# First steps of attention and of the first expert reordered in a one-core attention + gated MLP + expert kernel

## The edit

Eight edits, none of which alters the arithmetic:

- Loads: SP waits for the second head's keys to land before it issues the loads of the next pair and the first values, and for its queries before the loads after those.
- Weights of the first projection (`proj_w`): two of the first head's five places, filled by VectorE before, are filled by GpSimd, with a semaphore of their own. The second head's have one too.
- `project_first(1, 2)` and `(1, 3)` write the banks `ps_o` and `ps_p` and no longer the `ps_t` banks, and wait for the thresholds that read those banks. `turn` of the first step waits for four thresholds and no longer for eight.
- `keep_warm` (transposes of the identity that nobody reads): 40 for 36 at the start, and 5 new ones ahead of step 0.
- `own_queries(1)` on ScalarE comes before step 0, not after step 2's exponential.
- On VectorE the first denominators come after the maximum of step 3, not before it.
- The early rows' last two transposes come ahead of `ranks` of the last tile. The late rows' sums are written bank by bank (the order of the matmuls is as before).
- In the first `up` the first halves of two blocks (f = 0 and 2) are made before the wait for the second bank's high part.

```diff
-        first_proj_banks = (ps_o, ps_p, ps_t[0], ps_t[1])
+        first_proj_banks = ((ps_o, ps_p, ps_t[0], ps_t[1]), (ps_o, ps_p, ps_o, ps_p))
@@ SP
+            sp.wait_ge(first_in[2 + KEYS], 32)
             load_qk(1, 1)
             load_v(0, 0)
+            sp.wait_ge(first_in[2 + QUERIES], 32)
             load_qk(2, 0)
             load_v(1, 1)
@@ GpSimd
             pool.wait_ge(proj_split, 3)
+            pool.wait_ge(prefilled, 1)
+            other, cols = lanes(1), slice(0, 2 * NB)
+            nc.gpsimd.tensor_scalar(proj_w[other, 0, QUERIES, 0, cols], proj_l[other, QUERIES].bitcast(F32), SCALE, 1.0,
+                                    ALU.mult, ALU.mult)
+            nc.gpsimd.tensor_scalar(proj_w[other, 0, QUERIES, 1, cols], proj_h[other, QUERIES].bitcast(F32), SCALE, 1.0,
+                                    ALU.mult, ALU.mult).then_inc(proj_places, 1)
...
-            op.then_inc(proj_ready, 1)
+            op.then_inc(proj_ready_second, 1)
@@ TensorE, project_first
                 if r == 0:
                     pe.wait_ge(first_low, max(1, m))
+                    if m == 2:
+                        pe.wait_ge(proj_places, 1)
                 else:
                     pe.wait_ge(second_low, 2 + 2 * w)
-                    pe.wait_ge(bits_ready, m + 1)
-                    pe.wait_ge(proj_ready, 2)
+                    pe.wait_ge(bits_ready, m + 1 if m < 2 else m + 3)
+                    pe.wait_ge(proj_ready_second, 1)
...
-                    mm = nc.tensor.matmul(first_proj_banks[m][0:D, 0:G], ...
+                    mm = nc.tensor.matmul(first_proj_banks[r][m][0:D, 0:G], ...
@@ TensorE, turn
                         pe.wait_ge(first_norm, 1)
-                        pe.wait_ge(bits_ready, bits_done(0))
+                        pe.wait_ge(bits_ready, 4)
@@ TensorE, start
-            keep_warm(ps_t[1][:, 0:P128], 36)
+            keep_warm(ps_t[1][:, 0:P128], 40)
             pe.wait_ge(proj_ready, 1)
             pe.wait_ge(cleared, 2)
             for m in range(3):
                 project_first(0, m)
+            keep_warm(ps_s[1][:, 1, 0:P128], 5)
             period(0, 0, before=False)
@@ TensorE, late rows
-            def add_late(i):
+            def add_late(i, b):
...
-                for c in range(C):
+                for c in range(b * C // 2, (b + 1) * C // 2):
...
-            turn_early(2, 6)
+            turn_early(2, 8)
             ranks(NT - 1)
-            turn_early(6, 8)
-            for i in range(LATE):
-                add_late(i)
+            add_late(0, 0)
+            add_late(0, 1)
+            add_late(1, 0)
+            add_late(1, 1)
@@ TensorE, up
+                def place(f):
+                    b, i = divmod(f, CF // HB)
+                    return hid_banks[b][:, i * ROWS:(i + 1) * ROWS]
+
+                def highs(f, chunks):
+                    for c in chunks:
+                        for t, a_ in enumerate((w1_h, w1_l)):
+                            nc.tensor.matmul(place(f), a_[:, side, c, f * P128:(f + 1) * P128], high[:, c, :],
+                                             start=(c == 0 and t == 0), stop=False)
+
+                def lows(f):
+                    for c in range(C):
+                        mm = nc.tensor.matmul(place(f), w1_h[:, side, c, f * P128:(f + 1) * P128], low[:, c, :],
+                                              start=False, stop=(c == C - 1))
+                    return mm
+
+                ahead = range(0, C // 2)
+                if s_ == 0:
+                    highs(0, ahead)
+                    highs(CF // HB, ahead)
+                    pe.wait_ge(rowsT_high, 2)
                 for b in range(HB):
                     wait(pe, hidT_low, HB * (s_ - 1) + b + 1)
                     for i in range(CF // HB):
...
+                        f = CF // HB * b + i
+                        highs(f, range(C // 2 if s_ == 0 and b < 2 and i == 0 else 0, C))
                         if f == 0:
                             pe.wait_ge(rowsT_low, 2 * s_ + 2)
...
+                        mm = lows(f)
                     mm.then_inc(hid_made, 1)
@@ ScalarE
-                        if j == 2:
-                            own_queries(1)
...
             first_highs(QUERIES, 1)
+            own_queries(1)
             period(0, 0, before=False)
@@ VectorE
-                    if isinstance(P, int) and P == 0 and j == 3:
-                        denoms(0, 0)
                     if s:
                         maxes(P, j)
-                    if s and j > 0 and j % 3 == 0 and not (isinstance(P, int) and P == 0 and j == 3):
+                    if s and j > 0 and j % 3 == 0:
                         denoms(P, j // 3 - 1)
...
             nc.vector.tensor_scalar(proj_w[other, 0, KEYS, 0, cols], proj_l[other, KEYS].bitcast(F32), 1.0 / SCALE,
-                                    None, ALU.mult)
-            nc.vector.tensor_scalar(proj_w[other, 0, QUERIES, 0, cols], proj_l[other, QUERIES].bitcast(F32), SCALE,
-                                    None, ALU.mult)
-            op = nc.vector.tensor_scalar(proj_w[other, 0, QUERIES, 1, cols], proj_h[other, QUERIES].bitcast(F32),
-                                         SCALE, None, ALU.mult)
-            op.then_inc(proj_ready, 1)
+                                    None, ALU.mult).then_inc(proj_ready, 1)
```

More of the change, by code:

```diff
@@ L285, in build @@
         ps_p = psum("ps_p", [P128, 512], F32)
-        names = ("first_low q_own proj_in const_set ident_ready proj_split proj_ready prefilled "
+        names = ("first_low proj_places q_own proj_in const_set ident_ready proj_split proj_ready proj_ready_second prefilled "
                  "cleared blocks_set blocks_ready scales_ready first_high second_low ahead_high q_scaled qk_high qk_low v_split proj_made bits_ready scores_ready max_done "
@@ L297, in build @@
         sems = {n: sem(n) for n in names}
-        (first_low, q_own, proj_in, const_set, ident_ready, proj_split, proj_ready, prefilled,
+        (first_low, proj_places, q_own, proj_in, const_set, ident_ready, proj_split, proj_ready, proj_ready_second, prefilled,
          cleared, blocks_set, blocks_ready, scales_ready, first_high, second_low, ahead_high, q_scaled, qk_high, qk_low, v_split, proj_made, bits_ready, scores_ready, max_done,
@@ L910, in project_first @@
                 for n, of in enumerate(((k_a, k_b), (q_b, q_a))[w]):
-                    mm = nc.tensor.matmul(first_proj_banks[m][0:D, 0:G], proj_w[:, r, w, n, :], of[0][:, r, cols],
+                    mm = nc.tensor.matmul(first_proj_banks[r][m][0:D, 0:G], proj_w[:, r, w, n, :], of[0][:, r, cols],
                                           start=(n == 0), stop=(n == 1))
@@ L1225, in up @@
                     for i in range(CF // HB):
[L1226 to L1232, removed]
+                        f = CF // HB * b + i
+                        highs(f, range(C // 2 if s_ == 0 and b < 2 and i == 0 else 0, C))
                         if f == 0:
                             pe.wait_ge(rowsT_low, 2 * s_ + 2)
-                        for c in range(C):
-                            mm = nc.tensor.matmul(hid_banks[b][:, i * ROWS:(i + 1) * ROWS], w1_h[:, side, c, f:f + P128],
-                                                  low[:, c, :], start=False, stop=(c == C - 1))
+                        mm = lows(f)
                     mm.then_inc(hid_made, 1)
@@ L1576, in bits_first @@
                 bits(4 * r + m + 1, bits_ready, (k_b, q_b)[w][0][place_, r, half * G:(half + 1) * G],
-                     first_proj_banks[m][rows, 0:G], w, (k_thr, q_thr)[w][rows, :])
+                     first_proj_banks[r][m][rows, 0:G], w, (k_thr, q_thr)[w][rows, :])
             def maxes(P, j):
```

## What the kernel has to compute

```python
q_bits = (einsum('bhsd,dk->bhsk', q, proj) > 0);  k_bits likewise
mask   = bucket(q)[:, :, :, None] == bucket(k)[:, :, None, :]
scores = where(mask, scale * q @ k.T, -1e9)
attn   = softmax(scores);  x = attn @ v             # rows b*s, columns h*d
xn = x / rms(x) * rms_g
x  = (silu(xn @ w_gate) * (xn @ w_val)) @ w_out
e_idx = argmax(x @ gate);  factor = softmax_top(x) * sigmoid(x @ output_gate)[e_idx]
for e in range(8):                                  # rows whose e_idx is e
    out[rows] = factor[rows] * (relu(x[rows] @ w1[e]) @ w2[e])
```

## The kernel as it stood

| | |
|---|---|
| median of 3 runs | 759.52 us (759.28 to 759.74) |
| profiled execution, time | 760.22 us |
| its span | 758.5 us |
| PE busy | 742.8 us (98%) |
| PE weight load busy | 678.7 us (89%) |
| DVE busy | 477.7 us (63%) |
| ACT busy | 376.4 us (50%) |
| POOL busy | 300.9 us (40%) |
| mean granted TensorE clock | 0.996 of full |
| chain of waits, by engine | PE 87%, DVE 9%, issue 2%, POOL 1%, ACT 1% |
| DMA | 98.33 MB, mean 130 GB/s |

### Profiler output for the unedited kernel

How to read it: one execution, slowest core, us unless ns; L and a number is a source line. 1 busy time by engine, 2 the same in 40 slices (tenths; PEclk the granted TensorE clock), 3 DMA queues, 4 the chain that set the end, 5 groups by cost and what they waited for, 6 DMA issues and landing times.

```text
span 758.5 us, 13422 instructions
## 1 busy us (share of the span) xinstructions
PE 742.8 (98%) x4556; PEld 678.7 (89%) x4556; DVE 477.7 (63%) x930; ACT 376.4 (50%) x675; POOL 300.9 (40%) x346
## 2 busy tenths in 40 slices
PE   6999999999999999999999999999999999999996
PEld 5889899888889999999999998888899988889985
DVE  8899999999998754344343453336376654565430
ACT  5888888888898511111111123443435444455531
POOL 7778778779888754333334200111110111000111
PEclk9999999999999999999999999999999999999999
DMA  7797697687420131211111031003156757866400
GB/s 216 197 274 230 194 255 200 190 211 207 122 47 29 51 104 42 70 55 41 41 41 41 0 114 68 29 28 140 39 161 203 235 190 239 258 217 203 157 25 23
DMA packets 54677, 98.33 MB, mean 130 GB/s; under 512 B 7042, under 2 KB 21390, under 8 KB 54625
## 3 DMA queue, kind: packets, MB, share of 16 engines
q1 hardware_dynamic: 50390, 87.69, 39.4%
q0 software_dynamic: 2240, 6.31, 2.4%
q10 hardware_dynamic: 1995, 3.65, 2.0%
HBM read 57.99 MB, written 22.89 MB: 107 GB/s over the span
## 4 chain that ended last, share of the span: by engine, by line
PE 87%; DVE 9%; issue 2%; POOL 1%; ACT 1%; POOLq 0%; DVEq 0%; ACTq 0%
PE ps_s L993 13%; PE ps_t L1151 13%; PE ps_s L1231 8%; PE ps_t L993 7%; PE ps_t L946 7%; PE ps_p L1246 6%; PE ps_t L1246 6%; PE ps_s L1236 4%; PE ps_o L993 3%; PE ps_p L993 3%; DVE pT_l L1603 3%; PE ps_s L932 3%; PE ps_s L931 3%; DVE negmax L1583 2%; PE ps_o L961 2%
## 5 line engine op out<-in xcount | busy, mean ns | idle before, releaser
L743 POOL TENSOR_SCALAR probs<-probs,rden,alone 128x768 f32<-128x768 f32 x95 | 93.0, 991 | 32.8 <-DVE rden L1597 32.5
L1603 DVE TENSOR_TENSOR pT_l<-ps_t,pT_h 128x384 fp32r<-128x384 f32 x192 | 97.5, 548 | 3.0 <-ACT pT_h L1306 2.0
L993 PE MATMUL ps_s<-xn,w_h 128*128 128x384 f32 x384 | 97.4, 334 | 0.0
L1296 ACT ACTIVATE probs<-ps_s,negmax 128x768 f32<-128x768 f32 x96 | 87.0, 906 | 18.3 <-DVE negmax L1583 17.5
L1583 DVE TENSOR_REDUCE negmax<-ps_s 128x1 f32<-128x770 f32 x96 | 90.9, 947 | 4.6 <-PE ps_s L932 4.0
L1306 ACT ACTIVATE pT_h<-ps_t 128x384 fp32r<-128x384 f32 x192 | 85.1, 491 | 13.8 <-PE ps_t L946 12.5
L946 PE MATMUL ps_t<-ident,probs 128*128 128x128 f32 x576 | 86.9, 281 | 2.1 <-DVE pT_l L1603 0.9
L1778 DVE TENSOR_TENSOR expert_w<-piece,expert_w 128x2048 fp32r<-128x2048 f32 x32 | 72.6, 2289 | 17.3 <-ACT expert_w L1465 17.2
L872 POOL DMA_INDIRECT out_dram<-rows_out,rows_in x16 | 16.0, 1001 | 168.1 <-ACT rows_out L1495 168.1
L946 PEld LDWEIGHTS ps_t<-ident,probs 128*128 128x128 f32 x576 | 63.4, 141 | 20.2 <-DVE pT_l L1603 8.3
L993 PEld LDWEIGHTS ps_s<-xn,w_h 128*128 128x128 f32 x384 | 69.4, 188 | 0.0
(11 more groups left out here) (286 smaller groups left out, 1687.5 us busy)
## 6 DMA issues: line engine op xcount, KB each, us to landing
piece<-in_moe_w_dram SPq DMA_DIRECT2D x32, 1024.0 KB, 6.0
routed<-filler SPq DMA_DIRECT2D x60, 257.0 KB, 4.8
k_a<-qk_h SPq DMA_DIRECT2D x28, 192.0 KB
rows_in<-routed ACTq DMA_DIRECT2D x7, 481.9 KB, 4.6
rawv<-in_v_dram SPq DMA_DIRECT2D x8, 384.0 KB, 6.0
w_raw<-in_moe_w_gate_dram SPq DMA_DIRECT2D x12, 256.0 KB, 3.0
w_raw<-in_moe_w_val_dram SPq DMA_DIRECT2D x12, 256.0 KB, 3.3
wo_raw<-in_moe_w_out_dram SPq DMA_DIRECT2D x12, 256.0 KB, 2.6
```

The lines of the kernel that those rows point to most:

```text
L743: nc.gpsimd.tensor_scalar(pr, pr, rden[:, j:j + 1], alone[:, j:j + 1], ALU.mult, ALU.add).then_inc(norm_done, 4 - own if j % 3 == 1 else 1)
L993: mm = nc.tensor.matmul(unit_banks[tg][w][:, 0:G], a_[par][:, w, c, :], xn_at(tg, part, c), start=(n == 0), stop=(n == 3 * C - 1))
L1296: nc.scalar.activation(probs[:, j].rearrange("p (a n) -> p a n", a=2), third(ps_s[j % 2]), ACT.Exp, bias=negmax[:, j:j + 1], accum_out=psu ...
L1603: nc.vector.tensor_tensor(pT_l[u % 4][:], ps_t[kt % 2][:, 0:G], pT_h[u % 4][:].bitcast(F32), ALU.subtract).then_inc(low_ready, 1)
```

## A guess before measuring

TensorE, 98% busy, was taken as the bound, so only waits could be won back: 1.8 us in attention plus 0.4 us at the first expert, 2.2 us (up to 3.1), giving 757.3 us, range 756.3 to 758.8.

## On the chip

Run time stayed within half a per cent, down by 0.19%.

The changed kernel took 757.97 us in the median (757.43 to 758.74, 20 runs), the kernel before 759.37 us (758.98 to 760.34, 20 runs). The ratio is 0.9981 with a 95% interval of 0.9975 to 0.9986: 1.4 us faster, with 1.1 to 1.9 us in the interval. The profiled execution took 758.07 us, with a span of 756.3 us and a mean granted clock of 0.999. Its span is 2.2 us shorter than the one shown of before, so the two traces show more than the medians do. In the fence and in the text behind it, step 2's exponential is the one at 16.73 us and step 3's the one at 18.36 us.

A forecast was written before the change was run, and what follows sets the result against it.

The forecast's parts named there:

- The attention term: At the start of attention, queries made ahead and fewer waits bring the first transposes' conversions about 1.8 us earlier.
- The part about ScalarE: Step 4's maximum comes 2.5 us earlier, but normalization and two conversions between exponentials leave the transposes' conversions only 1.8 us earlier.
- TensorE paces attention: After the first transposes' conversions, TensorE sets the pace of attention and the gain of about 1.8 us should last.
- The first expert: Idle 0.24 us before the ranks and 0.23 us before the low product filled with transposes and matmuls: together 0.4 us.
- The two weight places: At the start of attention, two weight places fewer on VectorE give perhaps 0.2 us.
- The two ways to the other side: Delayed loads hold ScalarE after the first exponential, or the clock falls to 0.50 before the first transposes: about 1.5 us back.

## Review

### Why the prediction was right in direction and too large in size

**The main cause.** The kernel became 1.4 us faster (759.37 to 757.97 us) because ScalarE gets to the exponential of step 3 of the first pair sooner, and with it to everything behind it. With the attention edits alone it took 758.11 us where before took 759.14, so they give 1.03 us; with the edits at the first expert alone, 758.89 against 759.25, so they give 0.36 us. Moving only the scaled queries gave 0.06 us, moving only the first denominators behind the maximum 0.34 us, and both together 0.82 us: each had hidden the other. These medians are uncertain by some 0.7 us each; the traces carry the point. From step 2's exponential to step 3's it took 2.43 us before (2.75 in a second trace, in which the denominators themselves took longer), 2.43 with only the queries moved, 1.88 with only the denominators moved and 1.63 with both. VectorE held step 3's maximum back because the denominators before it waited for step 2's exponential, and ScalarE held itself and TensorE back by converting the queries behind that exponential.

**The attention term, forecast at 1.8 us and measured at 1.03 us, is the step that was mis-sized.** It is why 2.2 us were forecast in all and 1.4 us measured. It was read as the distance between two chains in a trace in which TensorE's granted clock had fallen to 0.50 of full, 1.2 GHz, at 20 to 22 us, after TensorE had been idle for 1.93 us. Between that trace and the one of the changed kernel the first conversion of the transposes does come 1.78 us earlier (24.29 to 22.51 us), but in three parts: 0.80 us between the exponentials of steps 2 and 3 (2.43 to 1.63), which is the new order; 1.09 us from step 3's exponential to the conversion (5.24 to 4.15); and step 2's exponential itself came 0.11 us later. The second part is what the fall of the clock had cost, and not what the order gives: the kernel before takes 4.16 us there in a second trace at full clock, and 4.15 us with 12 idle transposes put into the wait. Only executions with such a fall can win it back.

The longer executions are a minority: of 99 executions of the kernel before, 33 had a mean clock of 0.996 or less with a median of 759.91 us, the other 66 had a median of 759.09 us. Where the clock fell in these 33 was not traced, so the third is a rough count. The second trace of the same kernel had a full clock there, a wait of 1.13 us and a span of 757.3 us, not 758.5. The profiled execution itself had given the warning: it took 760.22 us, where the three timed runs took 759.28 to 759.74. It lies 0.85 us above the median of 759.37 us, and about that much the forecast counted too much. With the 12 idle transposes in the wait, no execution had a clock under 0.997 and the longest shrank from 760.51 to 759.41 us, but the median moved only from 759.25 to 759.09 us. The changed kernel has no such wait and kept 0.997 or more in all of its 20 executions; part of its 1.4 us is this, since against the 66 executions of before with the higher clock it is 759.09 less 757.97, 1.1 us, faster. That wait is not the only place where the clock can fall: with only the queries and the denominators moved, which removes it, two of 11 executions still had 0.996 and 0.994 and took 759.44 and 760.71 us.

**The part about ScalarE was right, in proportion.** It was forecast that the next maximum would come 2.5 us earlier but the first conversion of the transposes only 1.8 us; the two traces have 2.25 and 1.78 us, and against the kernel before with the idle transposes, which started alike and kept its clock, it is 1.04 and 0.81 us (20.45 to 19.41 and 23.32 to 22.51). In 13 of 14 traces the span equals the start of that conversion plus a constant (734.2 us, or 733.8 us with the expert part, to 0.1 us), so in them whatever happens before it on TensorE or VectorE counts only as far as it moves ScalarE. In the fourteenth a conversion for the next pair was put one step later; the first conversion of the transposes came 1.0 us earlier (21.50 us), but GpSimd, which needs the moved one, began 1.4 us later, and the kernel took 758.66 us: with that order GpSimd sets the pace. The new banks and the earlier transposes brought little of their own: with only the queries and the denominators moved, the transposes waited another 0.79 us for VectorE and the kernel still had 0.82 of the 1.03 us.

**That TensorE paces attention behind that and the gain lasts, was right**: in the two traces the gain is 1.78 us at the first conversion, 1.70 us at the last output of attention, and 1.71 us at the last tile's routing.

**The first expert, forecast at 0.4 us, measured 0.36 us.** Both idle times named, 0.24 us before the ranks and 0.23 us before the low product, are gone from the trace, and the span behind the first conversion is about 0.4 us shorter in all six traces that have these edits (leaving out the one with the conversion moved).

**The two weight places that VectorE no longer fills, forecast at 0.2 us and counted only in the upper end of 3.1 us, are not seen.** VectorE did start the first low part at 7.10 us, not 7.29, but the first projection started at 8.37 us, as before at 8.38. The 40 idle transposes ran until then: between 4.6 and 6.6 us TensorE ran 7 of them a microsecond in this execution, and 11 only after that; in the trace of before it was at 10 to 12 from 4.6 us on. Taking the extra transposes out gave 757.74 against 759.14 us, the same 1.40 us as the change, so a cost of theirs is argued, not shown.

**The two ways to the other side did not happen.** They were that the delayed loads hold ScalarE up, and that the clock falls again in the new gaps. Without the new waits for the loads the kernel took 757.95 us, 1.35 us under the kernel before of its session, where the whole change gives 1.40 us. The clock was full in the trace of the changed kernel and 0.997 or more in the mean of its 20 executions; single executions of its variants did have less (0.996 and 759.65 us without the waits for the loads, 0.995 and 758.92 us with the old warm transposes).

**What was given back to contention.** A first-head difference on VectorE (64x384, both operands in SBUF) took 1.33 us beside GpSimd's in the changed kernel and 0.56 us when GpSimd was made to wait for it; with that wait and four warm transposes fewer at the start (and none ahead of step 0) the kernel took 757.46 us, 1.84 us under the kernel before of its session and below both kernels of this case. The Trainium skill (GPSIMD Engine Reference, Specifications) says that GpSimd shares its SBUF interfaces with VectorE and contends with instructions that have two SBUF inputs; the two durations agree with it. The wait is not the only way to the 0.56 us: in all four traces in which VectorE began first it took that, once by the wait and three times by itself, and step 2's exponential then came at 16.00 to 16.13 us; in the ten others VectorE's difference took 0.93 to 1.39 us and that exponential came at 16.24 to 16.77 us.

**What stays open**: what the banks, the weights by GpSimd and the warm transposes each give of the last 0.2 us of the attention part (1.03 less 0.82 us, from two sessions), and how the 0.44 to 0.49 us by which the fastest kernel lies below its neighbours divide between GpSimd's wait, the warm transposes and the waits for the loads. Where in time the clock fell in the executions without a trace is open too.

### What to carry to other kernels

Before a saving is read off one trace, compare the profiled execution's own time and mean clock with the timed runs: here it was 0.7 us above their median, and 1.09 of the 1.78 us that its stretch promised were the half clock, which a second trace did not have. Where several engines work in a fixed order, look for one event whose start plus a constant gives the span in the variants (here ScalarE's first conversion of the transposes, in 13 of 14), and rate each edit by how far it moves that event. Distances between two events of one trace compare better than times from the start, which here differed by up to 0.8 us between traces at the same event. Two edits that each give next to nothing may give the gain together when each hides the other. And where two engines slow each other down, it is worth testing which of them should begin first.

### What the runs showed of the hardware that was not expected

- The same program runs its first transposes at different rates in different executions. Busy time by stretch of the kernel before, first in the trace shown, then in the second one; the count behind PE's busy time is of 128x128 transposes:

```profile
4.60:5.60 1.00, 1.00 (x10) 1.00 (x9) 0.79 (x6) 0.00 (x0) 0.51 (x3) 1.00 0.76 206
5.60:6.60 1.00, 1.00 (x12) 1.00 (x11) 0.86 (x8) 0.92 (x1) 0.00 (x0) 1.00 0.07 18
```

```profile
4.60:5.60 1.00, 1.00 (x7) 1.00 (x6) 0.79 (x6) 0.00 (x0) 0.51 (x3) 1.00 0.83 197
5.60:6.60 1.00, 1.00 (x7) 1.00 (x6) 0.85 (x8) 0.76 (x1) 0.00 (x0) 1.00 0.07 22
```

  10 to 12 transposes a microsecond against 7, with the granted clock given as 1.00 in both. The 36 transposes took 5.77 us in one and 6.72 us in the other. The Trainium skill (TensorE: Matmul & The Clock Gate, Part 1) says that the moment at which TensorE speeds up at a kernel's start differs from run to run, by 0.5 us to either side. The two traces agree that it differs, but by about 2 us; that the clock is the reason is not shown here, since the clock column does not change.
- The fall of the clock after an idle time is as irregular: after 1.93 us idle it fell in the trace of before (a 128x384 projection matmul took 0.55 us), after 1.92 us (VectorE's order alone) and 1.73 us (the changed kernel with the queries back) it did not (0.36 us), and in the kernel before a third of 99 executions had the lower mean clock.
- Which of the two engines begins first decides, and 0.1 us is enough: VectorE's difference took 0.56 us when it began 0.12 us ahead of GpSimd's (10.71 and 10.83 us, the second trace of before), and 1.33 us when it began 0.10 us behind it. The one that begins first keeps its length and the other is held until about its end. In the ten traces in which GpSimd's first difference began first it took 1.00 or 1.01 us, and VectorE's ended 0.41 to 0.43 us behind the end of it, however long before it had begun (0.93 to 1.39 us long in place of 0.56). In the three in which VectorE's began 0.04 to 0.12 us ahead, it took 0.56 us and GpSimd's ended 0.88 us behind the end of it (1.32 to 1.40 us long in place of 1.01).
